# Two chained MLPs: the low parts of the second by VectorE, one operation for a pair of blocks, in place of two on GpSimd

### What does this kernel compute?

```python
def reference(**kwargs):
    attn_out = _attn_ref(**attn_kwargs)          # (2, 4096, 192)
    x = attn_out.reshape(8192, 192)
    x = _moe_ref(x=x, **moe_kwargs)              # (sigmoid(x @ w_gate) * (x @ w_val)) @ w_out, d_ff 1536
    return _moe2_ref(x=x, **moe2_kwargs)

def _moe2_ref(x, w_in, w_out) -> np.ndarray:     # w_in 192 x 2048, w_out 2048 x 192
    h = x @ w_in
    g = h * np.cos(h)
    return (g @ w_out).astype(np.float32)
```

### Which lines change?

GpSimd's loop over the second MLP's low parts goes. VectorE gets `low_of`, which subtracts both blocks of a pair in one operation over 1024 columns, in the step of the pair after it: behind that step's two `frac` operations, ahead of `ahead_of_prod` (the output sums at step 1, `output2_bottom` at step 3) and of the two products. It waits for ScalarE's high parts of the pair (`hi2`). The last pair's low parts were VectorE's before and stay as they were.

```diff
             for c in range(F2 // CH):
                 split_wo2_lo(c)
-            def split_hidden(i, r):
-                if r % 2 == 0:
-                    pool.wait_ge(hi2, i * (RING // 2) + (r // 2 + 1))
-                nc.gpsimd.tensor_tensor(gl[:, r, :], hid[:, r, :], gh[:, r, :], ALU.subtract).then_inc(lo2, 1)
-
-            with pool.Fori(0, TILES * F2 // RING - 1) as i:
-                for r in range(RING):
-                    split_hidden(i, r)
-            for r in range(RING - 2):
-                split_hidden(TILES * F2 // RING - 1, r)
...
+            def low_of(j, r):
+
+                dve.wait_ge(hi2, j + 1)
+                nc.vector.tensor_tensor(two(gl, r), two(hid, r), two(gh, r), ALU.subtract).then_inc(lo2, 2)
+
             def step2(t, r, ahead_of_prod=None, at_end=None):
                 j = t * TWOS + r
                 frac_of(j, r, 0)
                 frac_of(j, r, 1)
+                if not (isinstance(j, int) and j == 0):
+                    low_of(j - 1, r - 1)
                 if ahead_of_prod:
                     ahead_of_prod()
                 prod_of(j, r, 0)
```

### Where does the old version spend its time?

One profiled execution on the slowest core, in us unless ns is written; L12 is line 12 of the kernel. 1 busy time (PEld: TensorE's weight loads), 2 busy tenths in 40 slices (PEclk: granted clock), 3 DMA queues, 4 the chain that ended last, 5 costly groups with the idle time before them and its releaser, 6 DMA issues.

```text
span 1234.2 us, 28442 instructions
## 1 busy us (share of the span) xinstructions
PE 1200.6 (97%) x10792; PEld 1039.5 (84%) x10792; DVE 907.6 (74%) x1393; ACT 743.2 (60%) x1262; POOL 367.5 (30%) x297
## 2 busy tenths in 40 slices
PE   4998999999999999999999999999999999999997
PEld 4777888888888888888888889999999989999986
DVE  8887888888888888888756666666666656666665
ACT  4454544445444454444558777777777777777775
POOL 5200000000000000000025555555555655555554
PEclk9899999999999999999999999999999999999999
DMA  9304211222111221121322212211221222012200
GB/s 224 92 26 122 83 58 51 57 83 83 57 51 57 83 83 57 51 57 51 105 76 78 65 52 64 64 45 32 64 64 51 64 64 63 20 58 64 64 1 27
DMA packets 29151, 80.52 MB, mean 65 GB/s; under 512 B 2500, under 2 KB 17474, under 8 KB 28992
## 3 DMA queue, kind: packets, MB, share of 16 engines
q1 hardware_dynamic: 29120, 80.08, 22.2%
HBM read 49.40 MB, written 18.87 MB: 55 GB/s over the span
## 4 chain that ended last, share of the span: by engine, by line
PE 46%; issue 26%; POOL 20%; DVE 4%; ACT 1%; SPq 1%; DMA 1%; POOLq 1%; DVEq 0%; ACTq 0%
PE up L858 29%; POOL gl L361 20%; PE acc L862 16%; SPq L233 1%; DMA xS<-xT 1%; DVE hid L679 1%; PE up L922 1%; DVE gl L695 0%; PE acc L1016 0%; POOLq L363 0%; ACT hid L444 0%; DVE xs L763 0%; DVE mixed L588 0%; POOL w1l L335 0%; DVE y_a L773 0%
## 5 line engine op out<-in xcount | busy, mean ns | idle before, releaser
L361 POOL TENSOR_TENSOR gl<-hid,gh 128x512 fp32r<-128x512 f32 x254 | 323.6, 1296 | 240.6 <-ACT gh L487 240.6
L719 DVE SCALAR_TENSOR_TENSOR tapw<-up,tapw 128x512 f32<-128x512 f32 x256 | 164.8, 686 | 105.5 <-ACT tapw L480 105.5
L858 PE MATMUL up<-xS,w1h 64*128 64x512 f32 x1152 | 237.6, 388 | 0.5 <-DVE mixed L588 0.5
L727 DVE TENSOR_TENSOR hid<-tapw,up 128x512 f32<-128x512 f32 x256 | 164.4, 684 | 86.1 <-ACT tapw L494 85.8
L444 ACT ACTIVATE hid<-up 128x512 f32<-128x512 f32 x192 | 115.0, 599 | 183.2 <-PE up L858 183.2
L480 ACT ACTIVATE tapw<-up 128x512 int32<-128x512 f32 x256 | 139.3, 596 | 135.3 <-PE up L858 135.2
L457 ACT ACTIVATE gh<-hid 128x512 fp32r<-128x512 f32 x192 | 121.5, 633 | 136.9 <-DVE hid L679 136.3
L858 PE MATMUL up<-xT,w1h 64*128 64x512 f32 x1152 | 195.5, 390 | 4.7 <-DVE hid L679 3.7
L862 PE MATMUL acc<-gh,wo 64*128 64x512 f32 x1152 | 196.7, 392 | 2.6 <-DVE y_a L631 2.6
L679 DVE TENSOR_TENSOR hid<-hid,up 128x512 f32<-128x512 f32 x192 | 131.5, 685 | 77.3 <-ACT hid L444 76.3
L354 POOL TENSOR_TENSOR w2l<-raw,w2h 128x384 fp32r<-128x384 f32 x8 | 8.1, 1016 | 573.6 <-ACT w2h L384 573.6
(11 more groups left out here) (99 smaller groups left out, 2015.4 us busy)
## 6 DMA issues: line engine op xcount, KB each, us to landing
xs<-in_x_dram SPq DMA_DIRECT2D x14, 960.0 KB
first_mlp_out<-outs SPq DMA_DIRECT2D x16, 768.0 KB, 3.3
xT<-first_mlp_out SPq DMA_DIRECT2D x16, 768.0 KB, 4.8
xS<-first_mlp_out SPq DMA_DIRECT2D x32, 384.0 KB, 6.7
xS<-xT SPq DMA_DIRECT2D x30, 384.0 KB, 4.9
out_dram<-outs SPq DMA_DIRECT2D x16, 384.0 KB, 2.6
raw<-in_moe_w_in_dram SPq DMA_DIRECT2D x16, 96.0 KB, 2.6
xs<-in_moe_w_out_dram SPq DMA_DIRECT2D x1, 1536.0 KB, 7.6
```

The costliest lines, as they stand in the source:

```text
L361: nc.gpsimd.tensor_tensor(gl[:, r, :], hid[:, r, :], gh[:, r, :], ALU.subtract).then_inc(lo2, 1)
L719: nc.vector.scalar_tensor_tensor(fracs[:, r % 2, h, :], two(up, r)[:, h, :], QUARTER, turns[:, h, :], op0=ALU.add, op1=ALU.subtract).then_ ...
L727: nc.vector.tensor_tensor(two(hid, r)[:, h, :], fracs[:, r % 2, h, :], two(up, r)[:, h, :], ALU.mult).then_inc(prod2_done, 1)
L858: return nc.tensor.matmul(up[:, bank, :], w[low][rows, k, cols], x_part[rows, u, part, :], start=n == 0, stop=n == PASSES - 1)
```

### How long did it take before?

| | |
|---|---|
| time, median of 3 runs | 1233.12 us (1232.67 to 1233.47) |
| the profiled execution | 1236.14 us, span 1234.2 us |
| TensorE matmul busy | 1200.6 us, 97% |
| VectorE busy | 907.6 us, 74% |
| ScalarE busy | 743.2 us, 60% |
| GpSimd busy | 367.5 us, 30% |

### What was predicted before the run?

The prediction took TensorE to set the second MLP's pace: about 40 us for fifteen boundaries, some 3 us for late products, less 1.2 us given back. It forecast 1276 us, 8 times in 10 between 1262 and 1294.

### What happened to the run time?

The kernel now needs 4.6% more time.

The changed kernel takes 1289.72 us (median of 4, 1288.48 to 1291.57) against 1233.25 us before: ratio 1.046, 95% interval 1.0444 to 1.0477, 56.5 us slower. The profiled execution has a span of 1289.8 us.

A forecast was written before the change was run, and what follows sets the result against it.

The forecast's parts named there:

- 40 us for the boundaries: At fifteen tile boundaries of the second MLP, VectorE's addition finishing the output tile ends 2.7 us later: about 40 us.
- 3 for late products: Products of the step before come later and may hold up the turning back by some tenths, some 3 us in all.
- 1.2 given back: TensorE's single wait for GpSimd's subtractions in the second MLP goes with their removal, giving back about 1.2 us.
- TensorE sets the pace, and VectorE's added work fits mid-tile: Second MLP: TensorE waits only a few times; eight new operations per tile fit VectorE's idle time, moving nothing mid-tile.
- No slack swallows it: At tile boundaries TensorE already waits for VectorE's addition, so nothing absorbs the 2.7 us delay; TensorE cannot make it up.
- A slower clock behind each gap would lie above: Behind each boundary gap TensorE's clock might slow, putting the time above the forecast; no size or chance of its own given.

### Why was the prediction right, and which terms were off?

The main cause of the measured 56.5 us is where the new operation stands. At a tile boundary VectorE has to finish the output tile out of two PSUM banks before TensorE can write the next up-projection there. The change puts the low-part subtraction ahead of that, and the subtraction waits for ScalarE. With all the new work kept, and only the output tile's copy and addition put ahead of the subtraction at the boundary, the kernel took 1240.31 us in place of 1289.72: 49 of the 56.5 us are the order. With the wait for ScalarE alone put ahead of the copy and addition in the old kernel, and no work moved, it took 1256.26 in place of 1233.07.

By medians the sum is 7.2 + 36.6 + 12.8 = 56.6 us: from the old kernel to the exchanged order (1233.07 to 1240.31); from there to the changed order with TensorE kept busy in the gap (1276.93); and from there to the changed kernel (1289.72).

The prediction's terms were 40 us for the boundaries, 3 for late products and 1.2 given back; on 1233.1 they make 1274.9 us, one less than the 1276 that it states. It gave a range of 1262 to 1294.

- *TensorE sets the pace, and VectorE's added work fits mid-tile.* Right. A step inside a tile took 4.31 us before (VectorE's first operation from 904.85 to 909.16) and takes 4.30 after (954.00 to 958.30), though VectorE is busy 140 us more in all.
- *The finished output comes 2.7 us later at each of 15 boundaries, 40 us.* Right in mechanism, a little large. Behind the turning back it comes 2.48 us later, 37 us in all, and the runs give 36.6. The operation took 1225 ns and not the estimated 1300, and the ends overlap.
- *No slack swallows it.* Right: waits of 0.2 us became waits of 2.65.
- *The products of the step before come later, some 3 us in all.* Too small: 0.37 us at each boundary, 5.6 us, as read from the interval between output tiles (35.53 to 35.90) with the order exchanged; that run's median is 7.2 us above the old kernel. That the late products are the reason is read from the trace (a 0.42 us step between pairs of matmuls that is 0.22 elsewhere, right behind the products' end); no run took this term away.
- *GpSimd's one 1.2 us wait is given back.* Wrong: the same 1.2 us wait, near the end of the kernel, is there for VectorE's operation. TensorE waited there for the first block of a pair alone, which GpSimd had ready 1.3 us after its start; VectorE makes both blocks at once, and has them ready after 1.23.
- *A slower clock behind each gap would lie above.* This was named as a risk and left out of the sum, and it is the term that made the forecast of 1276 us some 14 us low. The granted clock was 0.50 for about 3.4 us behind eight of fifteen gaps, each 1.6 us, 13 us. Filling the gaps with useless matmuls brought 12.8 us back while the wait stayed. The Trainium skill's page "TensorE: Matmul & The Clock Gate", Part 1, names two states of the clock, half and full, decided by TensorE's recent activity. The trace agrees: 0.50 and 1.00, and 1.00 throughout once the gaps were filled. That the time still lies inside the range is in part luck. The misses of the other terms (3.4 us too much for the boundaries, 4.2 and 1.2 too little for the products and the wait) nearly cancel, and the clock fell behind eight gaps only: seven more falls of 1.6 us would have made about 1301 us, by my estimate. Why it fell behind these and not behind the others stays open.

What made the change look attractive was the engines' pace: the pair's low parts took GpSimd 2.54 us and take VectorE 1.23. The Trainium skill's "GPSIMD Engine Reference", section 4.1, puts GpSimd at about half of VectorE's speed for elementwise operations with two inputs, and these rows agree (2.1 times; for one operation of 512 columns 1296 ns on GpSimd against 702 on VectorE, 1.8 times). But the slower operation was off the path, and the faster one was put onto it.

### What carries over to other kernels?

When work moves to an engine with idle time, look at what stands behind it in that engine's order, and what the moved work waits for: at each boundary an operation that releases another engine's buffer should stand ahead of one that waits. A timeline of one boundary shows this; busy shares don't. And price a new gap on TensorE twice, once for the wait and once for the half clock that may follow it (here 37 us and 13 us).

### What did the runs show of the hardware?

With gaps of 2.65 us TensorE's clock fell from 1.00 to 0.50 behind eight of fifteen boundaries, and it returned after about 3.4 us; at the boundary shown above it fell although TensorE had by then begun its next matmuls (the gap ended at 985.08, the clock fell near 986.4). Gaps of 1.6 us, 15 of them, left it at 1.00. With gaps of one length the loss came at some boundaries and not at others, often in turn; no run shows why.
